# Writing out the loops over the middle batches of an mLSTM and MLP kernel

**Profile.** One profiled execution on the slowest core, in us unless ns is written; L12 is line 12 of the kernel. 1 busy time (PEld: TensorE's weight loads), 2 busy tenths in 40 slices (PEclk: granted clock), 3 DMA queues, 4 the chain that ended last, 5 costly groups with the idle time before them and its releaser, 6 DMA issues.

```text
span 423.3 us, 7083 instructions
## 1 busy us (share of the span) xinstructions
PE 368.0 (87%) x2338; PEld 354.5 (84%) x2338; DVE 250.9 (59%) x413; ACT 198.6 (47%) x425; POOL 148.9 (35%) x135
## 2 busy tenths in 40 slices
PE   0385777478899999988999999899999999899997
PEld 0375767458899999878999999698999997799997
DVE  7555878947767376558664775567756533532330
ACT  3577565815564764147564752444728420231210
POOL 0315999521536263303542551233444400000000
PEclk9999999999999999999999999989999999999999
DMA  7999999951776655634767347518522000000001
GB/s 183 285 274 291 299 300 299 268 150 50 205 193 179 188 144 154 175 103 127 185 194 232 91 132 212 154 28 231 176 80 66 1 15 33 0 2 31 17 0 46
DMA packets 29595, 61.34 MB, mean 145 GB/s; under 512 B 4142, under 2 KB 19782, under 8 KB 29574
## 3 DMA queue, kind: packets, MB, share of 16 engines
q1 hardware_dynamic: 29574, 61.09, 51.2%
HBM read 57.05 MB, written 4.03 MB: 144 GB/s over the span
## 4 chain that ended last, share of the span: by engine, by line
PE 59%; DVE 11%; DMA 10%; issue 9%; POOL 5%; ACT 4%; SPq 2%; DVEq 0%; ACTq 0%; POOLq 0%
PE ps_intra L717 7%; PE ps_mlp L807 7%; PE ps_mlp L809 6%; PE ps_mlp L808 6%; PE ps_mlp L787 6%; PE ps_mlp L788 5%; PE ps_mlp L789 5%; DMA g_max<-gate_rows 4%; PE ps_mlp L755 4%; DMA v_sb<-v_rows 3%; PE ps_mlp L792 3%; PE ps_mlp L791 3%; DMA k_raw<-k_stack 3%; DVE x_sb L951 2%; POOL o_sb L527 2%
## 5 line engine op out<-in xcount | busy, mean ns | idle before, releaser
L983 DVE SCALAR_TENSOR_TENSOR h_lo<-ps_mlp,h_hi 128x384 fp32r<-128x384 f32 x80 | 43.6, 550 | 57.3 <-ACT h_hi L619 57.2
L619 ACT ACTIVATE h_hi<-ps_mlp 128x384 fp32r<-128x384 f32 x80 | 39.2, 489 | 78.3 <-PE ps_mlp L792 78.0
L807 PE MATMUL ps_mlp<-w_down_hi,h_hi 128*128 128x320 f32 x240 | 75.5, 315 | 0.4 <-DVE ut_lo L978 0.4
L808 PE MATMUL ps_mlp<-w_down_lo,h_hi 128*128 128x320 f32 x240 | 74.1, 309 | 0.0
L809 PE MATMUL ps_mlp<-w_down_hi,h_lo 128*128 128x320 f32 x240 | 74.1, 309 | 0.0
L590 ACT ACTIVATE probs<-g_max,gate_cols 128x128 f32<-128x128 f32 x192 | 59.4, 391 | 14.0 <-PE ps_intra L717 7.3
L717 PE MATMUL ps_intra<-v_sb,probs 128*128 128x41 f32 x384 | 57.8, 314 | 5.4 <-DVE probs L920 3.6
L717 PEld LDWEIGHTS ps_intra<-v_sb,probs 128*128 128x128 f32 x384 | 55.9, 228 | 6.4 <-DVE probs L920 4.4
L787 PE MATMUL ps_mlp<-ut_hi,w_up_hi 128*128 128x384 f32 x160 | 56.4, 353 | 3.5 <-DVE h_lo L983 3.3
L527 POOL TENSOR_TENSOR o_sb<-o_sb,den 128x320 f32<-128x320 f32 x24 | 27.3, 1138 | 82.1 <-DVE den L943 64.5
L788 PE MATMUL ps_mlp<-ut_lo,w_up_hi 128*128 128x384 f32 x160 | 54.2, 339 | 0.0
(11 more groups left out here) (83 smaller groups left out, 620.4 us busy)
## 6 DMA issues: line engine op xcount, KB each, us to landing
g_max<-gate_rows SPq DMA_DIRECT2D x24, 512.0 KB, 5.4
q_raw<-q_stack SPq DMA_DIRECT2D x24, 480.0 KB, 4.8
k_raw<-k_stack SPq DMA_DIRECT2D x24, 480.0 KB, 5.7
q_all<-q_heads SPq DMA_DIRECT2D x24, 180.0 KB, 3.4
v_sb<-v_rows SPq DMA_DIRECT2D x24, 164.0 KB, 3.7
k_sb<-k_rows SPq DMA_DIRECT2D x24, 160.0 KB, 3.4
o_sb<-o_rows SPq DMA_DIRECT2D x24, 160.0 KB, 4.2
out<-out_sb SPq DMA_DIRECT2D x24, 160.0 KB, 2.1
```

What stands on the lines that cost most here:

```text
L619: act.activation(out_ap, in_ap, func).then_inc(mlp_hi, 1)
L807: pe.matmul(o, h_hi[:, m, ts], w_down_hi[:, m], start=(m == 0), stop=False)
L808: pe.matmul(o, h_hi[:, m, ts], w_down_lo[:, m], start=False, stop=False)
L983: dve.scalar_tensor_tensor(out=h_lo[:, m], in0=bank(use, BT), scalar=0.0, in1=h_hi[:, m].bitcast(F32), op0=ALU.max, op1=ALU.subtract).then ...
```

**Old kernel.**

| what | value |
|---|---|
| time, median of 3 (lowest to highest) | 425.0 us (423.71 to 425.75) |
| span of the profiled execution | 423.3 us |
| TensorE matmul busy | 368.0 us (87%) |
| VectorE busy | 250.9 us (59%) |
| ScalarE busy | 198.6 us (47%) |
| GpSimd busy | 148.9 us (35%) |
| DMA | 61.34 MB, mean 145 GB/s |
| chain that ended last | TensorE 59%, VectorE 11%, DMA 10%, issue 9%, GpSimd 5%, ScalarE 4% |

**Reference program.**

```python
for t in range(S):
    m_new = np.maximum(f_gate[:, :, t] + m, i_gate[:, :, t])
    f_stab = np.exp(f_gate[:, :, t] + m - m_new)
    i_stab = np.exp(i_gate[:, :, t] - m_new)
    m = m_new
    C = f_stab[:, :, None, None] * C + i_stab[:, :, None, None] * np.einsum('bhd,bhe->bhde', vt, kt)
    n = f_stab[:, :, None] * n + i_stab[:, :, None] * kt
    h_tilde = np.einsum('bhde,bhe->bhd', C, qt)
    nq = np.einsum('bhd,bhd->bh', n, qt)[:, :, None]
    denom = np.maximum(np.abs(nq), 1.0)
    o = 1.0 / (1.0 + np.exp(-o_gate[:, :, t]))
    y[:, :, t] = o * h_tilde / denom

h = xt @ U @ V                        # xt is x with tokens last
u = x + h.transpose(0, 2, 1)
out = u + np.maximum(u @ w_ch1, 0.0) @ w_ch2
```

**Change tried.** On every engine the loop over the middle batches becomes a Python loop that writes the body out once for each batch, with b a constant. On four engines this takes the place of a loop of two passes and one written-out body; on TensorE, of a loop of three passes. Steps, their order, operands and semaphores stay the same.

```diff
-            with sp.Fori(1, B - 1) as b:
+            for b in range(1, B):
                 run(steady_steps(), b, b - 1)
-            run(steady_steps(), B - 1, B - 2)
             run(last_steps(), None, B - 1)
...
-            with pool.Fori(1, B - 1) as b:
+            for b in range(1, B):
                 run(steady_steps(), b)
-            run(steady_steps(), B - 1)
...
-            with act.Fori(1, B - 1) as b:
+            for b in range(1, B):
                 run(steady_steps(), b, b - 1)
-            run(steady_steps(), B - 1, B - 2)
             run(last_steps(), None, B - 1)
...
-            with pe.Fori(1, B) as b:
+            for b in range(1, B):
                 run(steady_steps(), b, b - 1)
             run(last_steps(), None, B - 1)
...
-            with dve.Fori(1, B - 1) as b:
+            for b in range(1, B):
                 run(steady_steps(), b, b - 1)
-            run(steady_steps(), B - 1, B - 2)
             run(last_steps(), None, B - 1)
```

**Estimate beforehand.** The prediction took TensorE as the bound, busy 65.45 of 66.40 us in a middle body. Gains of 0 to 1.2 us for two bodies and 0 to 0.95 for three, likely 0.7 us in all, gave 424.3 us, range 419.5 to 428.

**After the run.** Change in run time: +1.6%.

The kernel after takes 432.5 us (median of 4, 431.29 to 434.42); the kernel before took 425.38 us over its 4 runs beside it. The ratio is 1.0159, 95% interval 1.0110 to 1.0207: slower by 1.6%, 7.1 us, outside the predicted range of 419.5 to 428 us.

The account below looks back on a forecast made before the run.

Parts of the forecast that it names:

- the first one: Loops over the middle batches: the change removes loop branches and the register arithmetic behind waits and addresses.
- The comparison inside the kernel before: Second body looped 88.10 us, third with four engines straight 88.52 us: straight engines worth 0 to 1.2 us a body.
- the gain from constants: Over the middle bodies: 0 to 5.3 us, likely about 0.7 us since most idle time is data dependence.
- A register wait: TensorE, boundary of two up-projection units: step across 0.17 us as inside; at most 0.95 us idle a body left.
- 4.45 us on GpSimd: Issue in the second body, read as a wait for the denominator that the chain does not name.
- late instruction fetches of the straight code: TensorE's threefold code fetched late during transfers: three stalls of about 1 us a body, 433 us; chance of slower 0.18.

Follow-up runs that it names:

- the load in batch 1 alone: Against the change: everything written out, extra table load kept in batch 1 and taken out of batch 2; 428.62 us, ratio 1.0111 to the kernel before.
- the copies: Everything written out, one table load per body, two Copy activations on unused memory in place of the extra loads; 428.8 us, ratio 1.0094 to the kernel before.
- The three fully straight versions without the loss: All five engines written out: one table load per body, 425.47 us; both switches with openings apart, 424.51 us; one table load with scale first, 424.63 us.
- the three forms run both ways: Four engines written out, the same with openings apart, all five written out; GpSimd's scale put before its g_max wait gave 424.67, 423.57, 424.63 us.

**Why the prediction was wrong.**

**The main cause of the slowdown is two extra pairs of activation table loads on ScalarE, which the written-out loops switched on.** The branch that opens the output gates loads the exp table after its first sigmoid only if the batch number is a constant. In the loop it is a register for batches 1 and 2, so the load was left out; written out, it is a constant, and each of the two bodies has two more loads of 1.28 us. With the test narrowed so that the load is left out again in batches 1 and 2, and everything still written out, the kernel took 425.5 us; with the loops kept and that load put in it took 432.6 us, as much as the change itself (432.5 us). Each is shown with its own run, so the cause holds in both directions.

**The step that failed was the first one.** The prediction took the change to remove "loop branches and the register arithmetic" and to add nothing, so extra work on ScalarE stood at nothing in its sum without a reason; the runs showed 2.9 us of it in each of two bodies, worth 7 us of time. The text ahead of the prediction said that the steps stay the same. The list of steps did, but not what a step emits: the Python code asks in many places whether the batch number is a constant. Each such test had to be read once for batches 1 and 2. All the sums of the prediction were about waits, and the term that decided was no part of them.

**The comparison inside the kernel before was not a fair one for this.** The prediction read the third middle body (88.52 us, the second 88.10 us), already straight on four engines, as a model of the first two written out. But in it the second gate opening, which is for the next batch, does not take place. Its exp load after the first sigmoid forced no second sigmoid load: it has two table loads in either kernel, and ScalarE is away for 322.37 - 318.65 = 3.72 us there in the trace before. A natural comparison has to hold the same branches as the case it stands for.

**How 2.9 us of ScalarE became about 3.5 us a body.** ScalarE reads the MLP's products out of PSUM, and TensorE fills three PSUM banks in turn and must wait when all three are full. ScalarE was away from this for 7.54 us in one piece, before for 4.61 us. TensorE waited 2.6 us per body at 7.54 us away, 1.8 us when plain copies made it 6.7 us, and nothing at 4.61 us or less. With the same extra loads kept but the two gate openings one chunk apart, the kernel took 424.5 us: the loads cost nothing that can be measured if no stretch away exceeds about 4.9 us. Two waits of 2.6 us are 5.2 us of the 7.1.

The rest fits a fall of the granted clock right after the wait. The profiles of the four kernels with long waits (the change, the loops with the load put in, the load in batch 1 alone, the copies) hold seven waits of 1.8 to 2.65 us. Within 1.3 us of the end of five of them the granted clock was at half, for about 3.4 us; in the nine profiles without such a wait it never fell at that place, only in the first 15 us of a body or in the tail. Each such stretch costs TensorE about 1.7 us (an estimate: eleven matmuls at a step of 0.32 us in place of 0.17). In the profile of the change one of the two waits had it, which gives 5.2 + 1.7 = 6.9 us. How many the other runs had is not on record; their mean clocks only bound it. The change ran at 0.9860 and the same form without extra loads at 0.9887, at most 0.0027 x 432.5 = 1.2 us; the loops with the load put in ran at 0.9865 and the kernel before at 0.9946, at most 0.0081 x 432.6 = 3.5 us. With the waits that is 6.4 and 8.7 us, measured were 7.0 and 7.4 us. With the copies the mean clock was 0.993, above that of the form without them, so the clock's share is not settled.

The Trainium skill, page "ScalarE: Activation LUTs", section "Rules for kernel authors", says to group functions by table set and do all of one set before switching. The trace agrees in kind, as the change undid such a grouping; but the runs add that ungrouped switches cost nothing that can be measured where they are spread out (424.5 us, ratio to the kernel before 0.9990 to 1.0059). Its section "What ACT_TABLE_LOAD costs" gives 1283 ns for the load and about 1380 ns of drain at each switch. The load agrees (1.28 us here). The drain is not seen: the next activation starts 0.01 to 0.02 us after the load ends, and the load starts 0.02 us after the sigmoid before it ends, so the measurement decides for 1.3 us a switch here.

**What was right.** The prediction put the gain from constants at about 0.7 us of at most 5.3 us. None can be measured: 425.1 us with TensorE alone written out, 423.0 us with the other four, 425.5 us with all five, every interval of the ratio holding 1. A register wait opens no gap between two units of the MLP's first product (a step of 0.17 us between matmuls in either form). 4.45 us on GpSimd that the chain before put down to no engine was a wait for the denominator, as the prediction read it: the scale behind it began at 193.07 us, 0.08 us after the denominator was done, and after the change it starts 14.74 us after the body's start, before 14.78 us. The prediction also named a way to be slower: late instruction fetches of the straight code, three a body, for 433 us. That came near the measured 432.5 us by luck, as the kernel with all the straight code and without the extra loads took 425.5 us.

**What stays open.** The three fully straight versions without the loss ran at a mean clock of 0.989 against 0.995 before, at equal times, so the straight code may save a microsecond or two that the clock takes back; no run shows this. TensorE alone straight ran at 0.993, the openings apart with TensorE looped at 0.990 and, with GpSimd's scale moved ahead of its wait for a load, at 0.992, so no single part was found to bring it.

**What to carry to other kernels.**

Before a loop is written out, search the generator for every test of whether the loop variable is a constant: the instruction count of each engine is the cheapest check that only the control flow changed, and here 425 against 431 on ScalarE told all. Work on a helper engine that feeds the bottleneck through a few buffers is priced by its longest uninterrupted stretch against what the buffers hold, not by its sum. When a kernel holds a written-out copy of the loop body, it is a good model of unrolling only if its branches are those of the iterations in question.

**What the runs showed of the hardware.**

- Switching the activation table between sigmoid and exp took 1.28 us each time, with 0.02 us on both sides. Four more such loads in the whole kernel slowed it by 7 us where they lengthened one stretch (432.5 us), and by nothing that can be measured where two shorter stretches held them (424.5 us).
- After TensorE had stood still for 1.8 to 2.65 us in otherwise busy code, its granted clock fell to half (1.2 of 2.4 GHz) for about 3.4 us in five of seven cases, with a matmul step of 0.32 us in place of 0.17.
- "issue" in the chain of waits was, at 4.45 us on GpSimd, a real wait for another engine that was not attributed: the denominator on VectorE was done at 192.99 us, the scale began at 193.07 us.
- One load of g_max of 512 KB, waited for before a 0.7 us scale, let that scale begin between 0.2 and 4.9 us after its denominator in otherwise similar profiles. In the three forms run both ways 10 of 36 runs took over 426.5 us with the load waited for first, and none of 36 after the swap; that these very runs had the late landing was not traced.
- The granted clock was lower in the tail, 0.95 after the change and 1.00 before, on the same work: 64.81 and 62.17 us of busy time. The written-out form without extra loads had 0.95 and 65.05 us too.
